# Gated linear attention, eight experts and a feed-forward on one core: the first expert's weights loaded in twelve pieces, and each batch's attention rows stored in three

**Profile.** The page is one execution under the profiler, slowest core; times in us unless marked ns, Lnnn a source line. Parts: engine busy times, 40 slices in busy tenths (PEclk is TensorE's granted clock), DMA queues, the critical chain, the costliest instruction groups (busy, mean ns, idle before and its releaser), DMA issues.

```text
span 704.2 us, 13442 instructions
## 1 busy us (share of the span) xinstructions
PE 674.8 (96%) x5277; PEld 608.8 (86%) x5278; DVE 304.8 (43%) x663; ACT 270.7 (38%) x586; POOL 341.1 (48%) x275
## 2 busy tenths in 40 slices
PE   5899899995999999999999999999999999999997
PEld 4788788883899999999999988888888888888887
DVE  7889798988622222221222344223223223223321
ACT  5788798865444345344352221111111111111110
POOL 5234444547478788788799356250440530430012
PEclk9999999997999999999999999999999999999999
DMA  9999977203653984643733042021020000000001
GB/s 196 218 218 193 224 163 176 87 4 105 235 183 87 313 268 133 232 149 119 254 76 105 30 162 75 11 66 44 23 98 0 22 22 0 22 22 1 12 23 57
DMA packets 131061, 77.94 MB, mean 111 GB/s; under 512 B 105992, under 2 KB 121104, under 8 KB 130992
## 3 DMA queue, kind: packets, MB, share of 16 engines
q1 hardware_dynamic: 121840, 61.08, 31.9%
q0 software_dynamic: 4224, 10.65, 4.3%
q10 hardware_dynamic: 4928, 5.29, 2.2%
HBM read 62.56 MB, written 14.44 MB: 109 GB/s over the span
## 4 chain that ended last, share of the span: by engine, by line
PE 91%; DVE 3%; issue 1%; POOL 0%; ACT 0%; DVEq 0%
PE bank L1667 58%; PE bank L1694 5%; PE bank L1695 5%; PE bank L1696 5%; PE bank L1431 4%; PE bank L1528 3%; PE bank L1469 3%; PE bank L1537 2%; PE bank L1479 2%; PE bank L1516 1%; PE bank L1642 1%; PE bank L1458 1%; PE bank L1422 1%; POOL low_id L565 0%; DVE lg L1067 0%
## 5 line engine op out<-in xcount | busy, mean ns | idle before, releaser
L1667 PE MATMUL bank<-yh,ml 128*128 128x512 f32 x324 | 127.5, 394 | 0.0
L1667 PE MATMUL bank<-yh,mh 128*128 128x512 f32 x324 | 126.8, 391 | 0.0
L661 POOL DMA_INDIRECT out<-oo,ids x24 | 23.6, 985 | 197.2 <-DVE oo L1371 197.2
L602 POOL TENSOR_TENSOR wsp<-raw,wsp 128x1536 fp32r<-128x1536 f32 x28 | 97.6, 3510 | 12.2 <-ACT wsp L899 12.1
L1340 DVE SCALAR_TENSOR_TENSOR hTl<-bank,hTh 128x384 fp32r<-128x384 f32 (+4 forms) x64 | 36.9, 579 | 144.5 <-ACT hTh L881 144.2
L1667 PE MATMUL bank<-yl,mh 128*128 128x512 f32 x324 | 91.7, 391 | 0.0
L1667 PE MATMUL bank<-xh,wsp 128*128 128x384 f32 (+6 forms) x402 | 83.4, 343 | 1.0 <-ACT xh L920 1.0
L951 ACT CAST gh<-t 128x512 fp32r<-128x512 f32 x36 | 22.3, 620 | 154.6 <-DVE t L1382 154.6
L1667 PEld LDWEIGHTS bank<-yl,mh 128*128 128x128 f32 x324 | 60.9, 188 | 13.7
L1667 PEld LDWEIGHTS bank<-xh,wsp 128*128 128x128 f32 x402 | 70.4, 188 | 2.1 <-issue 1.2
L1667 PEld LDWEIGHTS bank<-yh,ml 128*128 128x128 f32 x324 | 60.8, 188 | 13.1
(11 more groups left out here) (258 smaller groups left out, 1253.5 us busy)
## 6 DMA issues: line engine op xcount, KB each, us to landing
raw<-in_moe_w SPq DMA_DIRECT2D x14, 1536.0 KB, 6.8
nat<-in_k SPq DMA_DIRECT2D x32, 144.0 KB, 3.3
nat<-in_q SPq DMA_DIRECT2D x32, 144.0 KB, 4.1
vt<-in_v SPq DMA_DIRECT2D x32, 144.0 KB, 2.9
attention_rows<-xc SPq DMA_DIRECT2D x4, 1152.0 KB, 6.4
yT_ff<-expert_columns SPq DMA_DIRECT2D x6, 768.0 KB, 4.6
nat<-in_alpha SPq DMA_DIRECT2D x30, 144.0 KB, 3.3
stg<-in_moe_w SPq DMA_DIRECT2D x3, 1152.0 KB, 17.6
```

The costliest lines, as they stand in the source:

```text
L602: g.tensor_tensor(wsp[:, to, 1, n, part], raw[:, n, part], wsp[:, to, 0, n, part].bitcast(f32), ALU.subtract).then_inc(w_lo[n], 1)
L661: g.indirect_dma_start(out=out, out_offset=bass.IndirectOffsetOnAxis(ap=ids[:, i, 0:1], axis=0), in_=oo[i % 2][:], in_offset=None).then_in ...
L1667: last = mm(o, x, y, start=(n == 0), stop=(n == len(todo) - 1))
```

**Old kernel.**

| | us |
|---|---|
| median of three runs | 703.04 |
| the profiled execution's own time | 705.94 |
| its span in the trace | 704.2 |
| TensorE busy, of the span | 674.8 (96%) |
| VectorE, ScalarE, GpSimd busy | 304.8, 270.7, 341.1 |
| start of the second product (L1528) of units 3, 4, 5, 6 | 47.76, 56.39, 65.02, 73.65 |
| start of the same product of units 7, 8, 9, 10, 11, 12 | 86.58, 95.20, 103.83, 112.45, 122.43, 131.06 |
| weight parts issued at | 27.74, 41.38, 54.99, 69.76, 91.31, 108.56 |
| mean DMA rate, 60 to 70 us and 70 to 80 us | 173 and 253 GB/s |

**Task.**

```python
# attention: q, k, v, alpha are (4, 8, 768, 48), f32
for t in range(S):
    state = alpha[:, :, t, :, None] * state + einsum('bhd,bhe->bhde', k[:, :, t], v[:, :, t])
    y[:, :, t] = einsum('bhd,bhde->bhe', q[:, :, t], state)
x = y.transpose(0, 2, 1, 3).reshape(3072, 384)      # the "attention rows"

# eight experts, one for each row
logits = normed(x) @ normed(expert_emb).T / tau
for e in range(8):                                   # w1[e] 384x1024, w2[e] 1024x384
    mask = argmax(logits, 1) == e
    x2[mask] = gate[mask, None] * (maximum(x[mask] @ w1[e], 0) @ w2[e])

# feed-forward, width 768
out = maximum(maximum(x2 @ m1, x2 @ m2), x2 @ m3) @ m_out
```

**Patch.** Each of the three w1 loads of one 128-row block becomes two of half its columns (256 KB), and the three w2 loads of 3, 3 and 2 blocks become six of 2, 1, 1, 2, 1 and 1 blocks (192 KB a block). One of the twelve goes out in each of the rounds 2 to 13. A batch's store becomes three stores of two of its six chunks (384 KB each), in rounds 7, 8, 9 and 11, 12, 13; the last two batches are stored after the loop, in three transfers each. A batch's completed store now counts 48 on the semaphore instead of 16, and GpSimd waits for a weight part in each unit instead of every second one.

```diff
+XO = 3 * 16
-        def store_x(b):
-            sp.wait_ge(act_X, CR + 8 * b + 8)
-            if b:
-                sp.wait_ge(x_out, CR + 16 * b)
-            sp.dma_start(xv[:, ds(b, 1)], xc[b % 2][:].rearrange("p (o c) n -> p o c n", o=1)).then_inc(x_out, 16)
-        w0_parts = [(0, c, 1) for c in range(KD)] + [(1, 0, 3), (1, 3, 3), (1, 6, 2)]
+        def store_x(b, third):
+            if third == 0:
+                sp.wait_ge(act_X, CR + 8 * b + 8)
+                if b:
+                    sp.wait_ge(x_out, CR + XO * b)
+            two = slice(2 * third, 2 * third + 2)
+            sp.dma_start(xv[:, ds(b, 1), two, :],
+                         xc[b % 2][:, two, :].rearrange("p (o c) n -> p o c n", o=1)).then_inc(x_out, 16)
+        w0_parts = [(0, 2 * c + h, 1) for c in range(KD) for h in range(2)] + [(1, *r) for r in ((0, 2), (2, 1), (3, 1), (4, 2), (6, 1), (7, 1))]
         def load_w0(i):
             n, k0, count = w0_parts[i]
-            m = (F, DM)[n]
+            m = (F // 2, DM)[n]
+            src = (kd(w2[0])[:, k0:k0 + count, :] if n else
+                   kd(w1[0])[:, k0 // 2:k0 // 2 + 1, m * (k0 % 2):m * (k0 % 2) + m])
             if i >= 2:
                 sp.wait_ge(w0_in[i % 2], 16 * (i // 2))
             sp.dma_start(raw0[:, n, m * k0:m * (k0 + count)].rearrange("p (k m) -> p k m", m=m),
-                         kd((w1, w2)[n][0])[:, k0:k0 + count, :]).then_inc(w0_in[i % 2], 16)
+                         src).then_inc(w0_in[i % 2], 16)
...
             load_one(m + 1, (m + 1) % UPB, 3)
-            if m % 2 == 0 and 2 <= m < 2 + 2 * len(w0_parts):
-                load_w0(m // 2 - 1)
-            if m % UPB == 0 and m >= 2 * UPB:
-                store_x(m // UPB - 2)
-        store_x(B - 2)
-        store_x(B - 1)
+            if 2 <= m < 2 + len(w0_parts):
+                load_w0(m - 2)
+            if m >= 2 * UPB - 1 and (m + 1) % UPB < 3:
+                store_x((m + 1) // UPB - 2, (m + 1) % UPB)
+        for b in (B - 2, B - 1):
+            for third in range(3):
+                store_x(b, third)
...
             if u >= 2:
-                if u % 2 == 0:
-                    pool.wait_ge(w0_in[(u // 2 - 1) % 2], 16 * ((u // 2 - 1) // 2 + 1))
+                pool.wait_ge(w0_in[u % 2], 16 * (u // 2))
...
-                act.wait_ge(x_out, CR + 16 * (b - 1))
+                act.wait_ge(x_out, CR + XO * (b - 1))
```

More of the change, by code:

```diff
@@ L439, in _ @@
             sp.wait_ge(got, 16)
-        sp.wait_ge(x_out, CR + 16 * B)
+        sp.wait_ge(x_out, CR + XO * B)
         sp.wait_ge(r_tab, 2)
@@ L574, in _ @@
         pool.wait_ge(r_inv, 1)
-        pool.wait_ge(x_out, CR + 16 * B)
+        pool.wait_ge(x_out, CR + XO * B)
         def gather(j, at):
@@ L1151, in _ @@
             dve.wait_ge(act_ss, CR + NT)
-            dve.wait_ge(x_out, CR + 16 * B)
+            dve.wait_ge(x_out, CR + XO * B)
             dve.wait_ge(r_id, NP_T)
```

**Predicted.** TensorE was taken to bound attention and what follows. Delays of 4.3 + 1.35 = 5.6 us should go, less about one microsecond for remnants: 703.0 - 4.6 = 698.4 us, range 696.6 to 702.8.

**Outcome.** The kernel needs nearly the same time, 0.32% less.

The changed kernel takes 700.49 us (median of 12 runs, 699.9 to 701.28) against 702.83 us (12 runs, 700.7 to 705.56) of the kernel before: a ratio of 0.9968, 95% interval 0.9956 to 0.998. It is 2.3 us faster, and its runs lie within 1.4 us of each other where those of before spread over 4.9 us. The forecast of 698.4 us had the right sign and twice the size: 4.6 us were to go.

What follows compares the result with a forecast made beforehand.

Steps and rivals of the forecast that it cites:

- TensorE's instructions arrive late: In attention, TensorE's own instructions, fetched through the same DMA engines, come late behind store bursts; two units run 4.3 and 1.35 us long.
- The clock falls with the gap: In attention, just after the 12.93 us unit in which TensorE stands 2.54 us, the granted clock is 0.85 over ten microseconds.
- Both delays should go: 5.6 us: In attention, the two overlong units return to TensorE's pace of 8.62 us, saving 4.3 + 1.35 = 5.6 us.
- the microsecond kept for remnants: About one microsecond of the two attention delays was expected to remain, so 4.6 us come off 703.0 us.
- The rival that the prediction named: In attention, six rounds with a store piece each delay fetches, 6 x 1.2 = 7.2 us: about 704.7 us; chance of slower 0.08.
- The largest burst, weights and rows together: In attention rounds, weight load plus batch store delays the fetch; cutting the largest from 1728 to 768 KB nears a harmless size.
- The weights' buffers, GpSimd's splits: Added transfers do no harm: buffers come free long before ScalarE needs them; GpSimd splits weight pieces tens of microseconds after loading.
- the last store: The last batch's store, in three issues of about 0.4 us, ends perhaps 1 us later, over 2 us before the gather.

**Why the prediction was right in kind and wrong in size.**

**The main cause.** The kernel is faster by 2.3 us (0.9968, interval 0.9956 to 0.998) because a batch's attention rows no longer leave in one transfer of 1152 KB. In three traces of the kernel before, TensorE stands for 1.40, 1.99, or 2.54 and 1.05 us in the middle of a product, behind a store, with a block of its own instructions starting on its way only within the last 2 us of the store's packets. With the stores alone cut in three the time is 700.25 us, ratio 0.9974 (0.996 to 0.9988); with the weight loads alone cut in twelve the ratio is 0.9999 (0.9985 to 1.0012). The cut also spreads a batch's pieces over three rounds, and whether the smaller pieces or the other times bring the gain was not tested apart. Both have something for them: pieces issued 3.1 to 3.3 us ahead of a unit's second product cost 0, 0 and 1.17 us, where all five whole stores with that lead cost 1.05 us or more; and a kernel with whole stores, done twice, that happened to issue them later took 700.41 us.

**TensorE's instructions arrive late: right.** Putting 32 instructions ahead of TensorE's program, and nothing else, moved the gap by fifteen pairs of weight load and matmul in the program, and took the time of the kernel with whole stores from 701.7 to 705.6 us, 2 of these 3.9 us by a later start of the first unit. A semaphore or data would have held the gap at its matmul. The gaps at one alignment lie 126 or five times 126 matmuls apart, which with their weight loads is 252 instructions or five times that. The Trainium skill says, in "Runtime: NRT & Kernel Launch", section "Instruction fetch mechanics", that an engine refills its instruction memory in blocks of 16 KiB, 256 instructions, by a DMA queue of its own while it executes, and that crossing a boundary is mostly hidden. The traces agree with the block (packets of 0.02 MB on the instruction queue, one every 4 to 8 us of this stage in the changed kernel, and the step of 252 instructions, on top of which come TensorE's waits) and with "mostly": behind a store of 1152 KB it was not hidden, and TensorE stood for up to 2.54 us.

**The clock falls with the gap: right.** After the gap of 1.99 us the granted clock of the ten microseconds from 110 to 120 is 0.83, between the levels of 2.4 and 1.2 GHz, and the eighteen turns (transposes) right behind it take 3.82 instead of 2.18 us. After the gap of 1.40 us they take 2.18 us, and the clock stays at 1.00. So 1.99 us of standing cost 3.87 us of the stage, and 1.40 us cost 1.72 us.

**"Both delays should go: 5.6 us", taken off 703.0: the step that failed.** The 5.6 us were read rightly from the trace, and the stage of attention, from the first unit's second product to the last's, is 5.62 us shorter in the changed kernel than in that trace. But that execution took 705.94 us, 2.9 us over the median from which they were taken. Two more traces of the unchanged kernel, of 703.84 and 702.21 us, have excesses of 3.87 and 1.72 us in that stage and just one gap each. Less its own excess, each of the three comes to 700.0 to 700.5 us; 705.94 - 5.6 = 700.3 us was what the same rows gave, or 701.3 us with the microsecond kept for remnants, and 700.49 us was measured. The median of 703.0 us held less than two full gaps, so more than half of the 5.6 us wasn't in it to be won. The rival that the prediction named, pieces that each delay a fetch, isn't seen in the trace of the changed kernel as it is; with 32 instructions put ahead of TensorE's program one gap of 1.17 us is there with the stores in three, too, where the whole store gave 1.98 us.

**"The largest burst, weights and rows together": half wrong.** The prediction laid the delay to the weights and the rows of one round together. With the weight loads of 576 and 384 KB left as they were and only the stores cut the whole gain came, and with the weights alone cut none. That the weights lengthen a gap where there is one isn't ruled out: their packets run in the same stretch without an instruction packet. Nor is it the amount alone: with the stores of batches 0 and 1 done twice the kernel took 700.41 us, where I expected 706 us or more. The pattern is that of a race between SyncE's program and TensorE's. In seven traces with whole stores, each of the five stores that SyncE issued 3.1 to 3.3 us ahead of a unit's second product cost a gap of 1.05 to 2.54 us; of the nine issued 2.6 us ahead or later eight cost none, and one, where the store was doubled, 0.54 us. The doubled stores were issued only 0.6 and 1.5 us ahead, and so mostly lost nothing; why that kernel's stores came at that time wasn't settled. When each fetch was requested isn't in the traces either. The Trainium skill states in "DMA: Bandwidth & Descriptors", section "Queues, rings and completion order", that each DMA engine takes turns between its queues, a packet at a time. By that rule alone the instruction packet would be served after a few packets of the store. In the execution of 703.84 us none started in the 4 us from 107 to 111, though in two other traces one did start in the midst of a whole store, with no gap behind it. What held the late ones up was not settled.

**The weights' buffers, GpSimd's splits: as said; the last store: later than said.** No wait of TensorE grew with them. The last batch's store ends its issue 2.1 us later against unit 15's second product (8.5 against 6.4 us), more than the 1 us allowed for, and still the gather starts 15.2 us behind unit 15's second product in both.

**What to carry to other kernels.**

When a trace shows an engine standing on "issue" in the middle of a product, look at which DMA packets run then and when the instruction queue's next packet comes; a long transfer there can be cut up and spread, which cost nothing that was measured here. Subtract what a trace shows from that execution's own time, never from the median, and where the runs of a kernel spread by several microseconds, ask first whether the trace is of an ordinary one. A change that removes a loss of chance is worth its mean, and shows in the spread as much as in the median.

**What the runs showed of the hardware.**

Thirty-two instructions more at the head of TensorE's program, none of which touches data, cost 3.9 us of 701.7: the first matmul started at 8.40 us and the first unit about 2 us later. The other 1.9 us or so go with where the block boundaries fall: of two traces the one of 702.6 us has no gap, the one of 705.4 us a gap of 1.98 us. So the alignment of the instruction stream is worth nearly as much here as the change under study. The clock makes the gaps cost unevenly: a stand of 1.40 us cost 1.72 us, one of 1.99 us went with a granted clock of 0.83 over ten microseconds and cost 3.87 us. In all seven gaps TensorE went on 2.0 to 2.6 us behind the start of the instruction packet.
